# Reading q in rows of six tokens, and placing ids and probabilities with VectorE, in a fused attention and expert kernel

## What was changed

Before, a unit's q came in two transfers, with two neighbouring tokens (512 B) in one run; a partition held three such pairs, 192 tokens apart. Now it comes as k and v do: one transfer, six neighbouring tokens of a head (1536 B) in one run. So column (j, p) of a unit is token 6p + j, and x holds the tokens of a batch in that order. What goes by token follows: the probabilities are read as 96 partitions of 96-byte runs (before: 18 rows of 2 KB, turned by four TensorE transposes), and VectorE moves them to their places by twelve copies, with the normalization behind them, in dense step 0 between `combine(0)` and step 1; before, the normalization stood in attention unit 1. The ids are made by a GpSimd iota in the order of reading, moved by twelve VectorE copies at the start, ahead of the embeddings' scaling, and copied by GpSimd into `x_rows` where an iota wrote them before.

```diff
-q_h = q.rearrange("b (u two) s d -> (b u) two s d", two=2).rearrange("u two (g p t) d -> u two p g (t d)", t=2, p=NP_)
+q_u, k_u, v_u = seq(q), seq(k), seq(v)
...
-                for h in range(2):
-                    sp.dma_start(qs[s][:, :, h, :], q_h[u, h]).then_inc(q_in[s], 16)
+                sp.dma_start(qs[s][:, :, :, :].rearrange("p h g n -> p h (g n)"), q_u[u]).then_inc(q_in[s], 16)
...
-            return xf[:, b * SPB:(b + 1) * SPB, c, :].rearrange("m g (p t) -> m g p t", t=2)
+            return xf[:, b * SPB:(b + 1) * SPB, c, :].rearrange("m g (t p) -> m g t p", t=2)
...
+            g.iota(row_number[:, :], [[0, 1]], base=0, channel_multiplier=1, ...)
+            g.iota(pid[:, :, :], [[S, B], [1, 2 * QG]], base=0, channel_multiplier=2 * QG, ...)
...
-                g.iota(acc[:, TPT * t:TPT * (t + 1), D + 1], [[P, TPT]], base=TK * t, channel_multiplier=1, ...)
+                g.tensor_copy(acc[:, TPT * t:TPT * (t + 1), D + 1], token_id[:, TPT * t:TPT * (t + 1)])
...
-                act.dma_start(prow[:, :], probs.rearrange("(t p) e -> t (p e)", p=P))
+                act.dma_start(prow[:, :, :], probs.rearrange("(b p j) e -> p b (j e)", b=B, p=NP_))
...
+            def place_probs():
+                dve.wait_ge(probs_loaded, 16)
+                for from_ in range(3):
+                    for to in range(4):
+                        j, t = first_of(from_, to)
+                        V.tensor_copy(pr[to * Q:(to + 1) * Q, t:TT:3, :],
+                                      prow[from_ * Q:(from_ + 1) * Q, :, :].rearrange("p b (j e) -> p (b j) e", e=E1)[:, j:2 * QG * B:4, :]).then_inc(probs_placed, 1)
...
+            place_ids()          # twelve copies of the same kind, pid to token_id
+            embedding_scale()
             copy_kv(0, 0)
             dve.wait_ge(enT_done, 1)
-            V.tensor_copy(pr[:, :, :], ps[:, 6, KC * E2:KC * E2 + E1 * TT]...)
...
-                if u == 1:
-                    constants()
...
                 combine(k)
+                if k == 0:
+                    place_probs()
+                    constants()
+                    dve.wait_ge(p_step, 6)
...
-                pe.wait_ge(probs_loaded, 16)
-                for e in range(E1):
-                    last = tr(ps[:, 6, KC * E2 + e * TT:KC * E2 + (e + 1) * TT], prow[:, :]...[:, :, e], ident[0:TT, 0:TT])
```

More of the change, by code:

```diff
@@ L111, in build @@
     kv = [at(f"kv{s}", [NP_, 2, 2, KHD], F32, (o if s < 2 else kvq23) + 9216 * (s % 2)) for s in range(KVS)]
-    qs = [at(f"q{s}", [NP_, QG, 2, 2 * DH], F32, (o if s < 2 else kvq23) + 9216 * (s % 2) + 6144) for s in range(KVS)]
+    qs = [at(f"q{s}", [NP_, 2, QG, 2 * DH], F32, (o if s < 2 else kvq23) + 9216 * (s % 2) + 6144) for s in range(KVS)]
     yn = at("attn_rows", [NP_, 2, QW], F32, o + 18432)
@@ L125, in build @@
     esq = at("emb_sq", [E2, D], F32, kvq23 + 18432)
-    prow = at("probs_rows", [TT, P * E1], F32, kvq23 + 20480)
+    prow = at("probs_rows", [NP_, B, 2 * QG * E1], F32, kvq23 + 20480)
+    pid = at("ids_by_row", [NP_, B, 2 * QG], F32, kvq23 + 20480 + 4 * B * 2 * QG * E1)
     xs = at("row_tile", [P, 2, ROW], F32, o)
@@ L187, in build @@
     powers = keep("powers", [P, 2])
+    token_id = keep("token_ids", [P, TT])
+    row_number = keep("row_number", [P, 1])
     unread = keep("unread", [P, 1])
@@ L231, in build @@
         enT_cleared, lgt_done, lgt_copied = sem("enT_cleared"), sem("lgt_done"), sem("lgt_copied")
-        p_step = sem("p_step")
+        p_step, probs_placed, ids_by_row_made, ids_placed = sem("p_step"), sem("probs_placed"), sem("ids_by_row_made"), sem("ids_placed")
         w1_in, w2_in, w1_summed, w1_hi, w2_hi = sem("w1_in"), sem("w2_in"), sem("w1_summed"), sem("w1_hi_done"), sem("w2_hi_done")
@@ L267, in seq @@
                 "u two (p j) d -> u p two (j d)", p=NP_)
-        k_u, v_u = seq(k), seq(v)
-        q_h = q.rearrange("b (u two) s d -> (b u) two s d", two=2).rearrange("u two (g p t) d -> u two p g (t d)", t=2, p=NP_)
+        q_u, k_u, v_u = seq(q), seq(k), seq(v)
         w1a_u = w1a.rearrange("e (c p) (f n) -> e f p c n", p=P, n=FQ)
@@ L278, in build @@
         out_bank = [psf[0:NP_, (2 + 2 * s) * 512:(2 + 2 * s) * 512 + QW] for s in range(2)]
-        xT_bank = psf[:, 6 * 512:6 * 512 + QW].rearrange("m (g t p) -> m g p t", t=2, p=P)[:, :, 0:NP_, :]
+        xT_bank = psf[:, 6 * 512:6 * 512 + QW].rearrange("m (g t p) -> m g t p", t=2, p=P)[:, :, :, 0:NP_]
         KV0 = 512 + 320
@@ L519, in _ @@
                 g.iota(t, pat, base=b, channel_multiplier=cm, allow_small_or_imprecise_dtypes=True).then_inc(consts_made, 1)
+            g.iota(row_number[:, :], [[0, 1]], base=0, channel_multiplier=1, allow_small_or_imprecise_dtypes=True).then_inc(consts_made, 1)
+            g.iota(pid[:, :, :], [[S, B], [1, 2 * QG]], base=0, channel_multiplier=2 * QG, allow_small_or_imprecise_dtypes=True).then_inc(ids_by_row_made, 1)
             def w1_sums(k):
@@ L583, in row_ids @@
                 pool.wait_ge(xo_lo_pool, OPS + 2 * t)
-                g.iota(acc[:, TPT * t:TPT * (t + 1), D + 1], [[P, TPT]], base=TK * t, channel_multiplier=1,
-                       allow_small_or_imprecise_dtypes=True).then_inc(ids_made, 1)
+                if t == 0:
+                    pool.wait_ge(ids_placed, 12)
+                g.tensor_copy(acc[:, TPT * t:TPT * (t + 1), D + 1], token_id[:, TPT * t:TPT * (t + 1)]).then_inc(ids_made, 1)
             def norms(b):
@@ L723, in _ @@
                 act.dma_start(gcol[DH:P, :], g_norm.rearrange("(d a) -> d a", a=1)).then_inc(gain_loaded, 16)
-                act.dma_start(prow[:, :], probs.rearrange("(t p) e -> t (p e)", p=P)).then_inc(probs_loaded, 16)
+                act.dma_start(prow[:, :, :], probs.rearrange("(b p j) e -> p b (j e)", b=B, p=NP_)).then_inc(probs_loaded, 16)
             def copy_in(u, s):
@@ L975, in _, with embedding_scale @@
             V.memset(enT[:, :, :], 0.0).then_inc(enT_cleared, 1)
[L976 to L981, removed]
+            def embedding_scale():
+                dve.wait_ge(en_norm, 2)
+                V.tensor_scalar(enn[:, 2:3], enn[:, 1:2], 1e-6, None, ALU.add).then_inc(en_step, 1)
+                dve.wait_ge(en_step, 1)
+                V.reciprocal(enn[:, 3:4], enn[:, 2:3]).then_inc(en_step, 1)
+                dve.wait_ge(en_step, 2)
+                V.tensor_scalar(embs[:, :], embs[:, :], enn[:, 3:4], None, ALU.mult).then_inc(en_step, 1)
             def copy_kv(u, s):
@@ L1011, in write_x, with first_of, place_ids @@
                 V.tensor_scalar(x_of(u), xT_bank, gcol[:, 0:1], None, ALU.mult).then_inc(x_out, 1)
+            def first_of(from_, to):
+                j = (from_ - to) % 4
+                return j, (3 * j + from_ - to) // 4
+            def place_ids():
+                dve.wait_ge(ids_by_row_made, 1)
+                for from_ in range(3):
+                    for to in range(4):
+                        j, t = first_of(from_, to)
+                        V.tensor_copy(token_id[to * Q:(to + 1) * Q, t:TT:3],
+                                      pid[from_ * Q:(from_ + 1) * Q, :, :].rearrange("p b j -> p (b j)")[:, j:2 * QG * B:4]).then_inc(ids_placed, 1)
@@ L1013, in constants @@
+            def place_probs():
+                dve.wait_ge(probs_loaded, 16)
+                for from_ in range(3):
+                    for to in range(4):
+                        j, t = first_of(from_, to)
+                        V.tensor_copy(pr[to * Q:(to + 1) * Q, t:TT:3, :],
+                                      prow[from_ * Q:(from_ + 1) * Q, :, :].rearrange("p b (j e) -> p (b j) e", e=E1)[:, j:2 * QG * B:4, :]).then_inc(probs_placed, 1)
             def constants():
+                dve.wait_ge(probs_placed, 12)
+                V.tensor_reduce(prs[:, :], pr[:, :, :], AX.X, ALU.add).then_inc(p_step, 1)
@@ L1015, in constants @@
                 dve.wait_ge(p_step, 1)
-                V.tensor_reduce(prs[:, :], pr[:, :, :], AX.X, ALU.add).then_inc(p_step, 1)
+                V.tensor_scalar(prs[:, :], prs[:, :], 1e-9, None, ALU.add).then_inc(p_step, 1)
                 dve.wait_ge(p_step, 2)
-                V.tensor_scalar(prs[:, :], prs[:, :], 1e-9, None, ALU.add).then_inc(p_step, 1)
+                V.reciprocal(prs[:, :], prs[:, :]).then_inc(p_step, 1)
                 dve.wait_ge(p_step, 3)
-                V.reciprocal(prs[:, :], prs[:, :]).then_inc(p_step, 1)
@@ L1021, in constants @@
-                dve.wait_ge(p_step, 4)
                 V.tensor_tensor(pr[:, :, :], pr[:, :, :], prs[:, :].unsqueeze(2).to_broadcast([P, TT, E1]), ALU.mult).then_inc(p_step, 1)
                 V.memset(two[:, :], 0.0).then_inc(p_step, 1)
-                dve.wait_ge(p_step, 6)
+                dve.wait_ge(p_step, 5)
                 V.memset(two[:, 0:2], 1.0).then_inc(p_step, 1)
+            place_ids()
+            embedding_scale()
             copy_kv(0, 0)
             dve.wait_ge(enT_done, 1)
```

(15 more changed lines are left out.)

## The program it belongs to

```python
kv = einsum('bhsd,bhse->bhde', k, v)          # linear attention: batch 4, 8 heads, 576 tokens, head 64
out = einsum('bhsd,bhde->bhse', q, kv)
x = out / sqrt(mean(out*out, -1) + 1e-6) * g_norm
x = x.transpose(0, 2, 1, 3).reshape(2304, 512)
# dense mixture, 4 experts (512 -> 1024 -> 512)
p = domain_probs / (domain_probs.sum(-1) + 1e-9)
x = sum over e of p[:, e] * (relu(x @ w1[e]) @ w2[e])
# routed mixture, 8 experts: cosine logits / tau, softmax, best expert e of each token
out = gate * (relu(x @ w1b[e]) @ w2b[e])
```

## Where the time went without the edit

| what | before |
|---|---|
| median of three runs | 1093.87 us |
| the profiled execution: time, span | 1093.86 us, 1092.0 us |
| TensorE busy | 98% of the span |
| VectorE, GpSimd, ScalarE busy | 75%, 64%, 48% |
| chain that ended last | TensorE 74%, GpSimd 10%, DMA 6%, VectorE 4%, issue 4% |
| DMA packets under 512 B, under 2 KB (cumulative), all | 9806, 49742, 104306 |
| one load of k or of v; one load of q (two a unit) | 288.0 KB; 144.0 KB |

### One profiled run, no edit

How to read it: one execution, slowest core, us unless ns; L and a number is a source line. 1 busy time by engine, 2 the same in 40 slices (tenths; PEclk the granted TensorE clock), 3 DMA queues, 4 the chain that set the end, 5 groups by cost and what they waited for, 6 DMA issues and landing times.

```text
span 1092.0 us, 18707 instructions
## 1 busy us (share of the span) xinstructions
PE 1075.7 (98%) x5900; PEld 947.8 (87%) x5901; DVE 817.0 (75%) x1329; ACT 526.0 (48%) x1014; POOL 698.9 (64%) x684
## 2 busy tenths in 40 slices
PE   8999999999999999999999999999999999999997
PEld 7997999899989889888989888899887788888885
DVE  4877888888886688888895778888875566666663
ACT  4783544454444344444534453454433356565653
POOL 2497877789868788789876877777734333333321
PEclk9999999999999999999999999999999999999999
DMA  9956887778722165877742243887739839969991
GB/s 240 256 147 198 282 284 268 267 268 283 261 85 87 59 222 173 303 269 270 270 172 78 78 156 134 300 298 272 267 132 351 297 126 337 359 209 364 373 393 80
DMA packets 104306, 252.98 MB, mean 232 GB/s; under 512 B 9806, under 2 KB 49742, under 8 KB 95787
## 3 DMA queue, kind: packets, MB, share of 16 engines
q1 hardware_dynamic: 97792, 237.54, 64.1%
q0 software_dynamic: 6240, 14.47, 3.9%
q10 hardware_dynamic: 203, 0.05, 0.0%
HBM read 173.09 MB, written 79.98 MB: 232 GB/s over the span
## 4 chain that ended last, share of the span: by engine, by line
PE 74%; POOL 10%; DMA 6%; DVE 4%; issue 4%; ACT 1%; SPq 1%; ACTq 0%; POOLq 0%; DVEq 0%
PE ps L1499 24%; PE ps L1500 24%; PE ps L1501 24%; DMA w_raw<-in_moe_w_dram 4%; POOL w_lo L543 2%; DVE x_rows L1087 1%; POOL w_lo L538 1%; POOL w_sums L527 1%; DMA q<-in_q_dram 1%; POOL dispatched_rows L608 1%; POOL w_sums L532 1%; DVE hT_lo L1076 1%; POOL w_sums L528 1%; POOL w_sums L530 1%; POOL x_ops_lo L576 1%
## 5 line engine op out<-in xcount | busy, mean ns | idle before, releaser
L1499 PE MATMUL ps<-w_hi,hT_hi 128*128 128x512 f32 x576 | 227.4, 395 | 2.5 <-DVE x_rows L1087 1.4
L1499 PE MATMUL ps<-x_ops_hi,w_hi 128*128 128x384 f32 x672 | 225.8, 336 | 0.0
L1501 PE MATMUL ps<-w_hi,hT_lo 128*128 128x512 f32 x576 | 225.3, 391 | 0.0
L1500 PE MATMUL ps<-w_lo,hT_hi 128*128 128x512 f32 x576 | 225.1, 391 | 0.0
L1501 PE MATMUL ps<-x_ops_hi,w_lo 128*128 128x384 f32 x672 | 225.0, 335 | 0.0
L1500 PE MATMUL ps<-x_ops_lo,w_hi 128*128 128x384 f32 x672 | 224.8, 335 | 0.0
L1087 DVE SCALAR_TENSOR_TENSOR x_rows<-ps,dense_probs,x_rows 128x512 f32<-128x512 f32 x270 | 192.6, 739 | 15.5 <-PE ps L1501 15.3
L552 POOL TENSOR_TENSOR w_lo<-w_raw,w_hi 128x512 fp32r<-128x512 f32 x96 | 148.2, 1565 | 12.2 <-ACT w_hi L786 8.0
L793 ACT ACTIVATE product<-ps 128x384 f32<-128x384 f32 x48 | 23.6, 491 | 238.2 <-PE ps L1501 238.2
L1499 PEld LDWEIGHTS ps<-w_hi,hT_hi 128*128 128x128 f32 x576 | 108.2, 188 | 26.3 <-DVE x_rows L1087 4.0
L1499 PEld LDWEIGHTS ps<-x_ops_hi,w_hi 128*128 128x128 f32 x672 | 126.2, 188 | 2.2
(11 more groups left out here) (240 smaller groups left out, 2079.2 us busy)
## 6 DMA issues: line engine op xcount, KB each, us to landing
w_slots<-split_parts SPq DMA_DIRECT2D x66, 1024.0 KB, 13.7
w_raw<-in_moe_w_dram SPq DMA_DIRECT2D x96, 512.0 KB, 3.6
ahead_raw<-in_moe_w_dram SPq DMA_DIRECT2D x64, 512.0 KB, 6.9
split_parts<-ahead_hi SPq DMA_DIRECT2D x64, 512.0 KB, 4.5
split_parts<-ahead_lo SPq DMA_DIRECT2D x64, 512.0 KB, 5.7
row_tile<-dispatched_rows POOLq DMA_DIRECT2D x76, 64.0 KB, 6.6
kv<-in_k_dram SPq DMA_DIRECT2D x16, 288.0 KB, 8.1
kv<-in_v_dram SPq DMA_DIRECT2D x16, 288.0 KB, 8.5
```

The lines of the kernel that those rows point to most:

```text
L1499: mm(out_, ah, bh, start=(first and m == 0), stop=False, skip_group_check=not final or not first)
L1500: mm(out_, ah, bl, start=False, stop=False, skip_group_check=not final or not first)
L1501: last = mm(out_, al, bh, start=False, stop=(final and m == n - 1), skip_group_check=not final or not first)
```

## Measured

Run time went up by 0.85%.

The kernel became slower: 1102.64 us, the median of six runs (1099.97 to 1105.65), beside 1093.01 us of six runs before (1091.37 to 1095.9). The ratio is 1.0085 with a 95% interval of 1.0066 to 1.0103, which is 7 to 11 us. The profiled execution took 1099.97 us, with a span of 1098.2 us; it was the fastest of the six.

A forecast was written before the change was run, and what follows sets the result against it. DMA loads and TensorE were taken to limit the attention units, and full TensorE the dense steps. Savings of 1.2, 1.7 and 1 us, together 3.9 us, with added VectorE work mostly fitting its room, gave 1090.2 us, range 1086.8 to 1094.2 us.

The forecast's parts named there:

- The step that priced the copies: Dense step 0, behind combine(0): twelve probability copies on VectorE cost at most 2.8 us, at half of two larger copies' 0.47 us.
- The 1 us for the moved normalization: Dense step 0 on VectorE: the normalization moved there adds about 1 us, by estimate.
- The step on VectorE's room: VectorE has room soon after the added work: it is busy 4.34 of 10 us from 90 to 100 us.
- a few tenths: Step 1: the added VectorE work may hold the partial sums, and so TensorE, for a few tenths of a us.
- The gain of 3.9 us in the attention stage: First 110 us: x reaches VectorE and GpSimd earlier, moving the rest forward; 1.2, 1.7 and 1 us, together 3.9 us.
- 1.2 us for the transposes of the probabilities: Attention path: removing four TensorE transposes and the wait ahead of them saves 0.65 + 0.56 = 1.2 us.
- 1.7 us for TensorE's waits near 26 us: Attention units: waits for k, v and q, 1.30 + 0.40 us, go if longer runs of q make loads faster.
- 1 us for later units: Later attention units: some tenths more of waiting are left there, put at 1 us as an estimate.
- The way to the other side: Loads bound by bytes, only 1.2 us gained, 3.8 us of VectorE work delays TensorE in full: about 1096.5 us; slower 0.08.

## Afterwards

### Why the prediction was wrong

It forecast 1090.2 us, faster by 3.7 us; the kernel took 1102.64 us, slower by 9.6 us beside the runs of before in the same session.

**The main cause: twelve small copies that wait for GpSimd, in a place where TensorE waits for VectorE.** The copies of the probabilities in dense step 0 took 9.4 us together, 0.6 to 1.2 us each where GpSimd was at work and 0.17 us where it was not. They push the first sum of step 1 back, and TensorE stood still 8.82 us for it. With the same copies written as sums over one element, in the same place and with GpSimd at work, the twelve took 2.36 us, TensorE's wait was 1.65 us, and the time went from 1102.64 to 1095.08 us (from 1.0085 to 1.0012 times the kernel before, each beside its own runs of before). With the copies in their own form, but in an attention unit where GpSimd is idle, they took 0.17 us each and the time was 1094.27 us (1.0003 times). The 95% intervals of both ratios contain 1.

The Trainium skill, page "SBUF — State Buffer", section "Who interferes with whom", has the rule: VectorE and GpSimd share a pair of ports of SBUF that goes to one of them for a whole instruction, copies of VectorE can claim it, and a reduction on trn2 never does. The trace agrees: 0.6 to 1.2 us against 0.17 us for the copies with and without GpSimd, 0.16 to 0.17 us for the reductions with it.

**The step that priced the copies failed.** The prediction took half of the 0.47 us that two larger copies took from PSUM, so at most 2.8 us for twelve; they took 9.4 us. The 2.8 us were a right bound for copies that stand alone (2.36 us in the attention unit where GpSimd was idle), and these are not alone: they read and write SBUF while GpSimd runs its series on the weights of steps 1 and 2. The 1 us for the moved normalization was near: it took 1.2 us. The kernel before had a row that shows the price, in the view of one line:

```profile
L1076 DVE SCALAR_TENSOR_TENSOR hT_lo<-sum,hT_hi x48: 545/1648/1658, 76.8 to 813.2; 128x384 fp32r<-128x384 f32 x48
```

One instruction of VectorE with both inputs in SBUF, always of the same shape, takes from 0.545 to 1.658 us. In the trace the seven of the 48 that start with no GpSimd instruction under way take 0.55 to 0.56 us; the other 41 take 1.64 to 1.66 us but for the first, which takes 0.88 us. An operation whose duration goes over a factor of three by what GpSimd does is a warning for any new work of VectorE in SBUF at that place.

**The step on VectorE's room failed too.** The prediction read that VectorE was busy 4.34 us of 10 us from 90 to 100 us, and took it that there was room for the copies behind `combine(0)`, at 77 us, with a few tenths of waiting for TensorE. The first sum of step 1 came 0.1 us behind the last operation of step 0 in the kernel before (77.79 us, after one that ran from 76.82 to 77.70 us), and TensorE waits for it at its sixth group of products. Room 13 us later does not help it. In the kernel with the reductions VectorE's 3.8 us (80.08 to 83.85 us) made 1.65 us of TensorE's waiting; this is what "a few tenths" should have been.

**The fall of the clock cost 2 us where it stood, and nothing that the end shows.** Behind its 8.82 us of standing still TensorE was granted 0.50 from 84 to 92 us (1.2 of 2.4 GHz), and the step's twelve products behind the gap took 4.0 us. With 37 dummy products in the gap the clock stayed at 1.00 and they took 2.4 us; the first add came 4.3 us behind the first sum instead of 6.3 us. Nothing of the 2 us was left at the last dense add: from step 0's last VectorE operation to there it took 766.0 us, against 765.4 us without the dummy products, and TensorE waited 2.2 us for later adds that it had not waited for without them. The time, 1104.38 us, does not show the 2 us either.

**The gain of 3.9 us in the attention stage did not come.** The prediction counted 1.2 us for the transposes of the probabilities, 1.7 us for TensorE's waits near 26 us and 1 us for later units, if longer runs of q made the loads faster. The packets did become fewer, from 11793 to between 7797 and 8404 from 10 to 50 us. But the loads moved 257 GB/s before, and 253, 258, 261, 263 and 269 GB/s in five profiles of other kernels that read q in the new way; the profile of the changed kernel had 278 GB/s. With about 30% fewer packets no rate clear of this spread was gained, so the number of packets did not set the pace. That the bytes did, or something that goes with them, fits this but was not tested by itself. The 1.2 us of the transposes did come back on TensorE: from the second unit's k'v to the third's it took 4.03 us in the changed kernel (9.86 to 13.89 us) and 5.25 us before (9.36 to 14.61 us). But TensorE then waited for the loads. It was 0.9 us ahead at the fifth unit (20.50 us instead of 21.37 us), and ahead of the sixth it waited 1.80 us for v, where it had waited 1.30 us before. In the four profiles of kernels that are the same up to there the sixth unit's k'v starts at 25.60 to 26.95 us; before, it started at 26.05 us. The Trainium skill, page "DMA: Bandwidth & Descriptors", section "Specifications", puts the least transfer for the full rate at 512 B; the traces do not speak against it, since the rate with runs of 512 B, 257 GB/s, lies inside the 253 to 278 GB/s with runs of 1536 B.

**The sum in the trace.** The profiles show no gain of the attention stage, and the dense steps lost 7.6 us. Step 0's last VectorE operation starts at 75.72 us in the changed kernel, and at 77.44, 78.83 and 79.06 us in the three other profiles of kernels that are the same up to there; before, it started at 76.82 us. The profiled execution of the changed kernel had the best attention stage of the four; on average it was 0.9 us later than before. From that operation to the start of the last dense add it took 757.9 us before and 765.4 us in the changed kernel. The adds in the view of one tile (durations in ns, then first and last start), before and changed:

```profile
L1087 DVE SCALAR_TENSOR_TENSOR x_rows<-ps,dense_probs,x_rows x270: 721/739/753, 104.7 to 834.7; 128x512 f32<-128x512 f32 x135
```

```profile
L1117 DVE SCALAR_TENSOR_TENSOR x_rows<-ps,dense_probs,x_rows x270: 721/737/753, 111.2 to 841.2; 128x512 f32<-128x512 f32 x135
```

With the copies as sums over one element the same stretch took 759.7 us, with the copies in the attention unit 758.7 us, and with constant probabilities and no copies 757.9 us. Of the changed kernel's terms the gap is 8.8 us and the slow clock 1.9 us (4.0 us for twelve products, which take 2.1 us at 0.173 us each), together 10.7 us, of which 7.6 us are left at the last dense add. In the kernel before TensorE lost 2.0 us in waits between 84 and 108 us that the changed kernel does not have; the 1.1 us that are missing then were not traced. The profiled execution is 6.1 us slower than that of before and the median 9.6 us. The 7.6 us and the 0.9 us of the average attention stage make 8.5 us, and the 1.1 us left lie inside the interval of 7 to 11 us.

**The way to the other side was named, with too low a price.** The prediction's sentence on the slower end (the loads bound by bytes, and the work of VectorE in TensorE's way in full, 1096.5 us) had both mechanisms. It gave the copies 2.8 us where they took 9.4, and being slower a chance of 0.08. The measured 1102.64 us lies 6.1 us beyond even this way; the price of the copies was 6.6 us too low.

### What to carry to other kernels

Before small operations of VectorE are moved, look at what GpSimd does at the new place, and whether there are operations of VectorE there whose durations go far apart for one shape; here a copy in SBUF of 24 elements a partition cost what a GpSimd instruction costs, and a reduction over one element did the same move without the wait. Room of an engine counts only up to the operation that another engine waits for next. Fewer and longer packets are worth something only if the rate of the loads goes up, and a full DMA share at a steady rate does not say that it will.

### What the runs showed that was not expected

A reduction over one element is the cheaper copy beside a busy GpSimd: 0.17 us instead of 0.6 to 1.2 us. A product of two 128x128 blocks of plain 32-bit floats is two rows of the trace and took 0.225 us in a row at the full clock. One program's attention stage handed x over between 47.84 and 49.94 us in four profiles; that spread is more than half of the gain that the change was thought to bring there.
